# Last down product of each expert layer summed in another order, and row numbers of two scatters copied early

## The edit

`down` is unchanged for all tiles in the loops. The last one of each layer becomes `down_last`. It waits for `y_ready` and `w_lo`, then for `h_high` (chunks 0 to 3 and 4 to 7 apart), does the 16 products that read `hTh`, waits for `h_split`, and does the 8 that read `hTl`. `h_high` gets one extra count at the start of a layer, so that every threshold is positive.

In layer 1 POOL copies the row numbers of the last two scatters into two more columns of `sidx` ahead of its loop, before the load of `first_row`. The last two scatters no longer copy or wait for a copy.

```diff
+        def scatter(rows):
+            pool.indirect_dma_start(out=dst[:, :], out_offset=bass.IndirectOffsetOnAxis(ap=rows, axis=0),
+                                    in_=t.y[:, :], in_offset=None, bounds_check=N - 1,
+                                    oob_is_err=False).then_inc(st.y_stored, 16)
...
+        def put_late(i, n):
+            if layer == 0:
+                put(i)
+            else:
+                pool.wait_ge(st.y_ready, i + 2)
+                hold(pool, s.passed_pool)
+                scatter(t.sidx[:, 1 + n:2 + n])
...
+        if layer:
+            pool.tensor_copy(t.sidx[:, 1:3], t.dst_i[:, bass.ds(tiles - 1, 2)]).then_inc(st.dst_picked, 1)
         pool.dma_start(t.first_row[:, :], src[0:1, 0:E]).then_inc(st.y_stored, 16)
...
-        put(pool.snap(tiles - 1))
-        put(tiles)
+        if layer:
+            pool.wait_ge(st.dst_picked, tiles)
+            hold(pool, s.passed_pool)
+        put_late(pool.snap(tiles - 1), 0)
+        put_late(tiles, 1)
...
+        def down_last(i, j, off):
+            off = pe.snap(off + KD * F)
+            pe.wait_ge(st.y_ready, i + 1)
+            pe.wait_ge(st.w_lo, j * NCH + NCH)
+            for c in range(KF):
+                if c % 4 == 0:
+                    pe.wait_ge(st.h_high, 2 * i + c // 4)
+                for n, part in enumerate((0, WBUF)):
+                    pe.matmul(t.PS[:, 2, :], t.hTh[:, c, :], t.W[:, bass.ds(off + (c * D + part), D)],
+                              start=c == 0 and n == 0, stop=False)
+            pe.wait_ge(st.h_split, 2 * i)
+            for c in range(KF):
+                last = pe.matmul(t.PS[:, 2, :], t.hTl[:, c, :], t.W[:, bass.ds(off + c * D, D)],
+                                 start=False, stop=c == KF - 1)
+            last.then_inc(st.down_done, 1)
...
-        down(tiles, n - 1, here)
+        down_last(tiles, n - 1, here)
...
         act.sem_inc(st.down_done, 1)
+        act.sem_inc(st.h_high, 1)
...
-                dve.wait_ge(st.h_high, 2 * i + f + 1)
+                dve.wait_ge(st.h_high, 2 * i + f + 2)
...
-        t.sidx = sb("scatter_rows", [P, 1], I32)
+        t.sidx = sb("scatter_rows", [P, 3], I32)
```

More of the change, by code:

```diff
@@ L1057, in put @@
             else:
-                pool.tensor_copy(t.sidx[:, :], t.dst_i[:, bass.ds(i, 1)]).then_inc(st.dst_picked, 1)
-                pool.wait_ge(st.dst_picked, i + 1)
+                pool.tensor_copy(t.sidx[:, 0:1], t.dst_i[:, bass.ds(i, 1)]).then_inc(st.dst_picked, 1)
+                pool.wait_ge(st.dst_picked, i + 2)
                 hold(pool, s.passed_pool)
[L1061 to L1064, removed]
+                scatter(t.sidx[:, 0:1])
+        def put_late(i, n):
[5 more added lines that the diff above has]
+                scatter(t.sidx[:, 1 + n:2 + n])
         fetch(0)
@@ L1183, in tensor @@
                 rest(j, first, end, here)
-        tiles = pe.value_load(t.tb_i[0:1, E:E + 1], min_val=1, max_val=MAXT - 1)
+        tiles = pe.value_load(t.tb_i[0:1, E:E + 1], min_val=E, max_val=MAXT - 1)
         n = active(pe)
         here, _ = halves(pe, n - 1)
-        down(tiles, n - 1, here)
+        down_last(tiles, n - 1, here)
         if layer == 0:
```

## The computation

```python
def _moe_ref(x, w_gate, w1, w2):
    logits = x @ w_gate                       # the second layer adds modality_bias[modality_id]
    expert_idx = np.argmax(logits, axis=1)
    ...                                       # softmax; gate_w = probability of the chosen expert
    for e in range(E):
        mask = expert_idx == e
        h = np.maximum(x[mask] @ w1[e], 0.0)
        out[mask] = gate_w[mask, None] * (h @ w2[e])
```

## The kernel as it stood

| | |
|---|---|
| median of 3 runs | 1046.15 us (1042.88 to 1047.5) |
| profiled execution, its own time | 1046.11 us |
| its span in the trace | 1044.2 us |
| PE busy | 965.2 us, 92% |
| DVE busy | 619.0 us, 59% |
| ACT busy | 391.5 us, 37% |
| POOL busy | 185.8 us, 18% |
| mean granted clock of PE | 0.961 of full speed |

### Its profile

How to read it: one execution, slowest core, us unless ns; L and a number is a source line. 1 busy time by engine, 2 the same in 40 slices (tenths; PEclk the granted TensorE clock), 3 DMA queues, 4 the chain that set the end, 5 groups by cost and what they waited for, 6 DMA issues and landing times.

```text
span 1044.2 us, 18844 instructions
## 1 busy us (share of the span) xinstructions
PE 965.2 (92%) x5357; PEld 818.0 (78%) x5358; DVE 619.0 (59%) x1644; ACT 391.5 (37%) x722; POOL 185.8 (18%) x259
## 2 busy tenths in 40 slices
PE   4999999999659999999999999639999999999994
PEld 3899999999547888888888888437888888888883
DVE  5766666666479888897896969694222225222231
ACT  3665565564162425333352433033222225222230
POOL 2273000000021111231221211012112112121110
PEclk9999999999669999999999999859999999999997
DMA  9898754720333333352452515014111115111110
GB/s 149 205 279 169 147 124 97 144 60 26 102 112 125 128 121 121 135 188 81 169 174 67 200 51 201 20 47 166 40 40 40 50 41 193 40 40 50 40 40 9
DMA packets 138521, 110.42 MB, mean 106 GB/s; under 512 B 101887, under 2 KB 114223, under 8 KB 138352
## 3 DMA queue, kind: packets, MB, share of 16 engines
q1 hardware_dynamic: 127440, 74.51, 27.0%
q0 software_dynamic: 11040, 35.42, 10.2%
HBM read 87.36 MB, written 23.33 MB: 106 GB/s over the span
## 4 chain that ended last, share of the span: by engine, by line
PE 88%; DVE 6%; issue 2%; DMA 1%; SPq 1%; DVEq 0%; ACT 0%; POOL 0%; POOLq 0%
PE PS L1135 29%; PE PS L1115 28%; PE PS L325 8%; PE PS L303 8%; PE PS L1123 4%; PE PS L313 4%; PE PS L1104 2%; PE PS L268 2%; PE PS L289 2%; PE PS L280 1%; DVE W L1243 1%; DMA k_rows<-in_k_dram 0%; SPq L56 0%; DMA xin<-attended,gather_rows 0%; DVE products L1254 0%
## 5 line engine op out<-in xcount | busy, mean ns | idle before, releaser
L1135 PE MATMUL PS<-W,hT_high 128*128 (+1 forms) x880 | 283.5, 404 | 3.9 <-DVE hT_low L1301 3.9
L1115 PE MATMUL PS<-W,xT_high 128*128 (+1 forms) x880 | 279.6, 399 | 6.2 <-DVE xT_low L1234 6.2
L1135 PEld LDWEIGHTS PS<-W,hT_high 128*128 128x128 f32 x880 | 162.9, 190 | 39.9 <-issue 4.3
L1115 PEld LDWEIGHTS PS<-W,xT_high 128*128 128x128 f32 x880 | 163.0, 190 | 38.8 <-DVE xT_low L1234 4.4
L1135 PE MATMUL PS<-W,hT_low 128*128 (+1 forms) x440 | 175.4, 399 | 0.0
L1115 PE MATMUL PS<-W,xT_low 128*128 (+1 forms) x440 | 173.6, 394 | 0.0
L1215 ACT ACTIVATE hT_high<-PS 128x512 fp32r<-128x512 f32 x110 | 59.8, 596 | 284.7 <-PE PS L1123 284.7
L1254 DVE CUSTOM_DVE_ANT_0 products<-y,gate_columns 128x512 f32<-128x512 f32 x236 | 148.8, 687 | 0.3 <-DVE logits_of_rows L1254 0.3
L1211 ACT ACTIVATE h<-PS 128x512 f32<-128x512 f32 x110 | 65.6, 597 | 176.3 <-PE PS L1115 176.3
L1262 DVE TENSOR_SCALAR y<-PS,gate 128x512 f32<-128x512 f32 x57 | 42.8, 751 | 146.4 <-PE PS L1135 142.9
L538 ACT ACTIVATE pbuf<-biased_scores,nmax 128x256 f32<-128x256 f32 (+1 forms) x192 | 87.3, 488 | 107.0 <-DVE nmax L425 105.5
(11 more groups left out here) (226 smaller groups left out, 1084.5 us busy)
## 6 DMA issues: line engine op xcount, KB each, us to landing
stage<-in_moe_w_dram SPq DMA_DIRECT2D x80, 512.0 KB, 4.7
mixed<-y POOLq DMA_DIRECT2D x30, 256.0 KB, 2.3
q_rows<-in_q_dram SPq DMA_DIRECT2D x32, 192.0 KB, 3.7
k_rows<-in_k_dram SPq DMA_DIRECT2D x32, 192.0 KB, 4.1
v_rows<-in_v_dram SPq DMA_DIRECT2D x32, 192.0 KB
attended<-x_rows SPq DMA_DIRECT2D x16, 384.0 KB, 3.3
v_before<-in_v_dram SPq DMA_DIRECT2D x32, 150.0 KB
stage<-in_moe_w_dram POOLq DMA_DIRECT2D x8, 512.0 KB, 9.3
```

The lines of the kernel that those rows point to most:

```text
L1115: last = pe.matmul(t.PS[:, f, :], lhs[:, c, :], t.W[:, bass.ds(w + part, 512)], start=c == 0 and n == 0, stop=c == KD - 1 and n == 2)
L1135: last = pe.matmul(t.PS[:, 2, :], lhs[:, c, :], t.W[:, bass.ds(off + (c * D + part), D)], start=c == 0 and n == 0, stop=c == KF - 1 and n ...
```

## Expected

PE was taken as the bound, busy 92% of the span with the chain of waits through its matmuls. 2.40 (layer 0) + 3.12 (layer 1) + 0.41 (scatter) = 5.93 us off 1046.11 gives 1040.2 us, range 1037.8 to 1043.4.

## Timing with the edit

Run time went down by 0.51%.

| | before | after |
|---|---|---|
| median of 10 runs | 1046.54 us (1042.85 to 1047.83) | 1041.11 us (1039.32 to 1042.0) |
| ratio | | 0.9949, 95% interval 0.9939 to 0.9959 |
| profiled execution, its own time | 1046.11 us | 1042.00 us |
| its span | 1044.2 us | 1040.0 us |
| mean granted clock of PE | 0.961 | 0.964 |

The kernel became 5.4 us faster, 0.51%. The forecast was 1040.2 us, 5.9 us less than the profiled execution, in a range of 1037.8 to 1043.4 us.

The account below looks back on a forecast made before the run.

Parts of the forecast that it names:

- Part 1: Start of the last `down`: PE starts 1.32 us earlier in layer 0 and 1.31 us earlier in layer 1.
- Part 2: PE's clock in both last `down`s: it stays up, 24 matmuls in 5.61 us, 1.80 and 1.81 us less.
- Part 3: End of layer 0: DVE becomes the bound at the last gate, so 2.40 us of 3.12 us are gained.
- Part 4: End of layer 1: the last gate starts as much earlier as PE ends, 3.12 us.
- Part 5: Last scatters: the copy with its semaphore goes, the stall at the last scatter stays, gain 0.41 us.
- Rival (a): Last scatter: its stall goes as well, 1038.8 us; chance 0.22.
- Rival (b): Last `down`s: clock falls again, in one 1041.3 or 1042.0 us, chance 0.20; in both 1043.1 us, chance 0.10.
- (c): Last `down`s: PE starts no earlier, something other than `hTl` is late; only 0.41 us won, 1045.7 us; chance 0.03.
- (d): Layer 1's tile loop: moved code needs a fetch in each of 26 tiles, 23 us, 1063 us; chance 0.02.

Follow-up runs that it names:

- e1: The changed kernel without the early copy of row numbers, so the new last `down` alone; 1040.34 us, ratio 0.9948.
- e4: The changed kernel with the last `down` waiting for the lower part of h at its start, as before; 1046.39 us, ratio 1.0006.
- e3: The kernel before, with 18 small matmuls of unused result ahead of the wait of each last `down`; 1043.37 us, ratio 0.9974.
- e5: The changed kernel with the last gate of each layer moved from DVE to ACT, into its own buffer; 1040.44 us, ratio 0.9944.
- e11: The changed kernel with one more tiny load on POOL behind the last scatter, waited for at the end; 1040.11 us in one run.
- e10: The changed kernel with three more tiny loads on POOL at the start of layer 1, waited for there; 1041.06 us in one run.
- e6: The changed kernel with 24 semaphore increments on POOL as padding ahead of the last scatter; 1041.82 us, ratio 0.9959.
- e12: e9 with three more tiny loads on POOL between its loop and the second-last scatter; 1034.49 us, ratio 0.9885.
- e7: The changed kernel with 22 small matmuls of unused result in PE's gap ahead of layer 1's second `up`; 1039.35 us, ratio 0.9929.
- e2: The changed kernel with the last `down` as before, so the early copy of row numbers alone; 1045.88 us, ratio 0.9995.
- e9: The changed kernel with last gate on ACT, 22 small matmuls in layer 1's first gap, 26 and 22 in routing; 1036.10 us, ratio 0.9902.

## Review

### Why the prediction was right, point by point

**The bound.** PE, as read. Its idle time and its low clock at the two last `down`s were the cost; e1 to e4 show each.

**Part 1, the start.** Forecast 1.32 and 1.31 us earlier. The last `down` starts 661.41 - 659.84 = 1.57 us and 1023.45 - 1021.86 = 1.59 us behind `turn_h`, against 2.97 us: 1.40 and 1.38 us. I had counted one wait too many. Behind `y_ready` stand two more waits (`w_lo` and `h_high`), as two stood behind `h_split` before (`y_ready` and `w_lo`), and the start comes 0.42 us behind `y` (DVE's gate ends at 660.24 + 0.75 = 660.99 us, PE starts at 661.41), much as it came 0.40 us behind `hTl` before. The price of a wait was right: e4, which has a fourth one, idles 2.04 us and not 1.94.

**Part 2, the clock.** The cause was right (1.94 us of idle time and a clock of 0.50 behind it before, 0.93 us and 1.00 in e3) and its size was off. I took 7.42 - 5.61 = 1.81 us, and it is 1.55 (e3). The mis-sized term is the 5.61 us: in the chain it is counted from the end of the transposes at 1017.20 us, and the first matmul of that `down` starts under them, at 1016.96 us:

```profile
1016.61 0.60 PE L1104 MATMUL PS<-ident,xin 128*128 128x128 f32 x4
1016.96 0.72 PE L1135 MATMUL PS<-W,hT_high 128*128 x2
```

A `down` that starts from standstill has no such overlap and takes 5.86 us (from 1023.45 to 1027.28 + 2.03 us in the kernel after). The same row cannot price both. The error did not reach layer 0, where DVE and not PE is the bound.
In the profiles 8 transposes and 0.53 to 0.60 us, and in e3 8 transposes, 18 small matmuls and 0.93 us, were followed by no fall; 8 transposes and 1.94 or 2.04 us were. Whether the transposes have a part in it, no run here tells.

**Part 3, layer 0.** Forecast 2.40 us with DVE as the new bound; the trace says 2.42, and e5 shows the bound by taking it away.

**Part 4, layer 1.** Forecast 3.12 us, measured 2.92: the 0.26 us too much for the clock less 0.07 too little for the start.

**Part 5, the scatters.** Forecast 0.41 us with the stall kept; measured 0.43, stall kept. My reason (it is the program's last DMA) was wrong: e11 has a DMA behind it and the stall stays, e10 moves it by loads far ahead. The early copy ahead of the loop cost nothing that reaches PE: the first gate waits for `first_row` as before, and PE's `down` that reads `hTl` starts 718.67 - 714.18 = 4.5 us after it is ready. Timeline of the kernel after:

```profile
709.32 0.18 POOL L1103 COPY scatter_rows<-dst_i 128x2 int32 x1 [11.39 <-DVEq L900]
712.23 0.75 DVE L1297 TENSOR_SCALAR y<-PS,gate 128x512 f32<-128x512 f32 x1 [1.16 <-DMA first_row<-mixed]
```

**The sum and the rivals.** 5.93 us forecast, 5.77 us in the three places, 5.4 us in the medians. Of the 0.4 us between the last two a part may be executions of the kernel before in which the clock does not fall at one of the places; its runs reach down to 1042.85 us. A run of it at 1042.79 us, taken with e1 to e4, has a mean granted clock of 0.965 where most have 0.961, and e6 shows that a fall can stay out, but at which place it did in these runs is not known. Rival (a), stall gone, did not come true in this change, but e10 and e12 show it is to be had. Rival (b) is excluded by the windows, (c) by the earlier start of both last `down`s, (d) by the loops: layer 1 from its first `down` to the last `turn_h` takes 303.2 us in both kernels. The forecast lay so close to the bound of 0.5% that the chances of faster and same were nearly even; the result, 0.51% with an interval of 0.41 to 0.61%, lies on that bound as well.

### What to carry to other kernels

A wait of two microseconds on PE cost nearly twice its length here: 1.94 us of standing still, and 1.55 us more (e3) because the clock fell to 0.50 behind it. Look at the granted clock behind each gap before you price it, and take the price of a stretch from one that starts in the same way. Where the operands of a sum come ready at different times, do first the products whose operands are there; the new order alone changed nothing in the time (e4, ratio 1.0006), and the late wait hid behind the 3.99 us of the upper products. Where a gap can't be closed, try small matmuls on constants that fill it: with 18 in e3 and 22 in e7 the clock stayed at 1.00 where it had been at 0.50, and at one gap in layer 1 that gave 1.6 us in the profile, with no work moved at all.

### What the runs showed of the hardware that I had not expected

Ahead of a last `down` the clock fell behind a gap of 1.94 or 2.04 us in all six cases profiled (the kernel before, e2 and e4, both layers each), and behind a gap of 0.53 to 0.93 us in none of 22. 18 matmuls of 128 bf16 columns in 1.17 us were enough to move a gap from the one group to the other. But the length of a gap does not settle it everywhere: behind 2.1 us ahead of layer 1's second `up` the clock fell in ten profiles and stayed up in one, e6. The fall came after PE had resumed, by 1.1 us in the earlier trace rows and by 1.5 us in layer 1 of e2, so the row that pays is not the row that waits.

The last indirect DMA on POOL started 2.35 us behind the step ahead of it, where the one before it started 0.92 us behind the earlier trace rows. 24 instructions ahead of it (e6) or a DMA behind it (e11) left this stall in its place, and with three loads of 32 bytes more ahead of the last two scatters it stood at the first of the two (e10, e12); what decides the place, no run shows. In e12 that saved 3.03 - 1.59 = 1.44 us between the last gate and the last scatter, against e9.
